# Interleaving DVE's correction of one MLP 2 chunk with the numerator steps of a later chunk

## The chip, the core and the metric

The kernel runs on one core of a Trainium2 chip. The engines of the core are named as the profile names them: PE (TensorE, matmuls; PEld are its weight loads), DVE (VectorE), ACT (ScalarE), POOL (GpSimd) and SP (SyncE, which only issues DMAs here). Each has its own instruction queue and works through it in order; semaphores are the only link between them. The metric is device time of one execution in microseconds (us), the median of several.

## What is computed

```python
# taps: 8 heads, 7 taps; softmax over the taps, then a causal sum over 7 rows of x
w = exp(weight_gen - max(weight_gen)); w = w / (sum(w) + 1e-9)
x = einsum('bshk,bskhg->bshg', w, last 7 rows of x)      # 8192 tokens x 192
# MLP 1
h = x @ moe_w_in                                          # 192 -> 2048
x = (h - tanh(h)) @ moe_w_out                             # 2048 -> 192
# MLP 2: a rational function instead of h - tanh(h)
h = x @ moe2_w_in
P = a[0] + a[1]*h + a[2]*h**2 + a[3]*h**3
Q = 1 + |b[0]|*|h| + |b[1]|*h**2
out = (P / (Q + 1e-6)) @ moe2_w_out
```

All in float32.

## The kernel before

Tokens are worked in 16 blocks of 512, the 2048 hidden units in 16 chunks of 128, so one chunk is a tile of 128 partitions x 512 tokens. `body(n)` is one step of the pipeline: MLP 1 of block n and MLP 2 of block n-1, each cut into two halves of 8 chunks. A step runs: MLP 1 up matmuls of 8 chunks, then 8 chunks of MLP 2 with the MLP 1 down matmuls beside them, and both once more. So each of the 16 blocks has two halves of MLP 2, 32 in all; beside 30 of them MLP 1 of the next block runs, beside the last block's two there is none. The order on each engine is written out by hand; nothing else schedules.

PE, in one half of MLP 2 (index cc from 0 to 7), does for each cc: five up matmuls of MLP 2's chunk cc into bank `hid[:, cc % 2]` (L387 to L391), five down matmuls of MLP 1 (L395 to L399), and from cc = 3 on the eight down matmuls of MLP 2's chunk cc-3 (L407, in `down2_chunk`). Those wait for `g2_ready` of their chunk. The up matmuls from cc = 2 on wait for `num_ready` of chunk cc-2, which says that its bank has been used up. In the following half's MLP 1 part, up chunks 0 and 1 wait for `num_ready` of MLP 2's last two chunks, up chunks 2 and 3 for their `g2_ready`, and the down matmuls of the last three chunks stand between them.

For one chunk of MLP 2, ACT reads the bank three times (L344 starts the numerator in `num`, L347 the quadratic term in `quad`, L348 the linear term in `lin`, with `hid2_read` at the end). POOL adds `lin` to `quad` (L265). ACT then takes logarithm and exponential (L357, L369) to get a first reciprocal of Q into bank `hid[:, 2 + c % 2]` (`rec_ready`). ACT's order is: the three reads of chunk cc, then logarithm and exponential of chunk cc-1. From the fourth on, each exponential waits for `g2_ready` of the chunk two before, which used the same bank; and L347 waits for `g2_ready` of the chunk four before.

DVE does two things for a chunk. The numerator steps are L579 (`num` times h) and L581 (plus a coefficient, times h; `num_ready`). The function `newton` corrects the reciprocal and applies it, in three steps: L527 (Q times the reciprocal, into `quad`; `newton_done`), L530 (numerator plus a[0], times the reciprocal, into the bank; `scaled_done`), and L534, which waits for both and writes the finished activation into `num` (`g2_ready`). In a half, DVE runs `newton` of chunk c-2 and then the numerator steps of chunk c. The last two chunks' `newton` follow in the next MLP 1 part, one ahead of each of the first two L547 (the subtraction h - tanh(h)).

In the trace, `num`, `quad` and `lin` are all one tensor, `work`, so every one of these steps reads as work<-work.

Of the kernel before, what the change touches and what calls it, by code (L numbers as in the profile page):

```python
# [8 lines left out]
ALU = mybir.AluOpType  # L9
# [10 lines left out]
S_SLOTS = 6  # L20
W_SLOTS = 4
A_SLOTS = 4
Q0 = 1.0 + 1e-6
# [4 lines left out]
def taps_mlp_mlp_kernel(nc, x, weight_gen, w_in1, w_out1, w_in2, w_out2, a, b, out):  # L28
# [8 lines left out]
    NC = F // P  # L37
# [12 lines left out]
    with ExitStack() as ctx:  # L50
        def sb(name, shape, dt=F32):
            return ctx.enter_context(nc.sbuf_tensor(name, shape, dt))

        def sem(name):
# [11 lines left out]
        neg = sb("neg", [P, 8])  # L66
# [22 lines left out]
        num, quad, lin = (work[:, 0:S_SLOTS, :], work[:, S_SLOTS:S_SLOTS + W_SLOTS, :],  # L89
                          work[:, S_SLOTS + W_SLOTS:, :])  # L90
# [4 lines left out]
        hid = ctx.enter_context(nc.psum_tensor("hid", [P, 4, 512], F32))  # L95
# [17 lines left out]
        hid2_ready, hid2_read, q_ready, ln_done, rec_ready = map(  # L113
            sem, ("hid2_ready", "hid2_read", "q_ready", "ln_done", "rec_ready"))
        s2_done, num_ready, newton_done, scaled_done, g2_ready, down2_done, res_ready = map(
            sem, ("s2_done", "num_ready", "newton_done", "scaled_done", "g2_ready", "down2_done", "res_ready"))
# [16 lines left out]
        def known(n, low, high):  # L133
            return not isinstance(n, int) or low <= n < high

        def has1(blk):
            return known(blk, 0, NB)

        def has2(blk):
            return known(blk, 0, NB)  # L140
# [40 lines left out]
        def weight_low(eng, i, raw):  # L181
            eng.wait_ge(up_hi_ready[i], 2)
            eng.tensor_tensor(up_lo[i][:, :], raw[:, 0, :], up_hi[i][:, :].bitcast(F32),
                              ALU.subtract).then_inc(up_ready[i], 1)

        def weight_tail_low(eng, i, raw):
            eng.wait_ge(up_hi_ready[i], 1)
            eng.tensor_tensor(up_tail_lo[i][:, :], raw[:, 1, :], up_tail_hi[i][:, :].bitcast(F32),
                              ALU.subtract).then_inc(up_ready[i], 1)
# [276 lines left out]
        def _(dve):  # L466
# [7 lines left out]
            def taps_centre(blk):  # L474
                dve.wait_ge(taps_in, 16 * blk + 16)
                nc.vector.tensor_reduce(tap_stat[:, 0, :], taps[:, :, :], AX.X, ALU.max).then_inc(tap_step, 1)
                dve.wait_ge(tap_step, 2 * blk + 1)
                nc.vector.tensor_tensor(taps[:, :, :], taps[:, :, :],
                                        tap_stat[:, 0, :].unsqueeze(2).to_broadcast([P, TPB * H, K]),
                                        ALU.subtract).then_inc(tap_step, 1)  # L480

            def taps_scale(blk):
                dve.wait_ge(tap_exp, blk + 1)
                nc.vector.tensor_reduce(tap_stat[:, 1, :], taps[:, :, :], AX.X, ALU.add).then_inc(tap_norm, 1)
                dve.wait_ge(tap_norm, 3 * blk + 1)
                nc.vector.tensor_scalar(tap_stat[:, 2, :], tap_stat[:, 1, :], 1e-9, None, ALU.add).then_inc(tap_norm, 1)
                dve.wait_ge(tap_norm, 3 * blk + 2)
                nc.vector.reciprocal(tap_stat[:, 1, :], tap_stat[:, 2, :]).then_inc(tap_norm, 1)
                dve.wait_ge(tap_norm, 3 * blk + 3)
                nc.vector.tensor_tensor(taps[:, :, :], taps[:, :, :],  # L490
                                        tap_stat[:, 1, :].unsqueeze(2).to_broadcast([P, TPB * H, K]),
                                        ALU.mult).then_inc(taps_ready, 1)
# [26 lines left out]
            nc.vector.tensor_tensor(down1_tail[:, :, D1:2 * D1], raw_down[:, :, P:D],  # L519
                                    down1_tail[:, :, 0:D1].bitcast(F32), ALU.subtract).then_inc(down1_ready, 1)  # L520

            def newton(blk, c):

                j = blk * NC + c
                q, s, r = quad[:, c % W_SLOTS, :], num[:, c % S_SLOTS, :], hid[:, 2 + c % 2, :]
                dve.wait_ge(rec_ready, j + 1)
                nc.vector.scalar_tensor_tensor(out=q, in0=q, scalar=Q0, in1=r, op0=ALU.add,  # L527
                                               op1=ALU.mult).then_inc(newton_done, 1)
                dve.wait_ge(num_ready, j + 1)
                nc.vector.scalar_tensor_tensor(out=r, in0=s, scalar=neg[:, 0:1], in1=r, op0=ALU.add,  # L530
                                               op1=ALU.mult).then_inc(scaled_done, 1)
                dve.wait_ge(newton_done, j + 1)
                dve.wait_ge(scaled_done, j + 1)
                nc.vector.scalar_tensor_tensor(out=s, in0=q, scalar=-2.0, in1=r, op0=ALU.add,  # L534
                                               op1=ALU.mult).then_inc(g2_ready, 1)

            def body(n):
                for half in range(2):
                    left = n - 2 if half == 0 else n - 1
                    left_c = NC if half == 0 else HALF  # L540
                    for cc in range(HALF):
                        if has2(left) and cc < 2:
                            newton(left, left_c - 2 + cc)
                        if has1(n):
                            i = n * NC + half * HALF + cc
                            dve.wait_ge(tanh_ready, i + 1)
                            nc.vector.tensor_tensor(g1[:, cc % G_SLOTS, :], hid[:, cc % 4, :], g1[:, cc % G_SLOTS, :],  # L547
                                                    ALU.subtract).then_inc(g1_ready, 1)
                        if half == 0 and has2(n - 1):
                            if cc == 3:  # L550
                                dve.wait_ge(split2_hi, 2 * n - 1)
                                nc.vector.tensor_tensor(in_lo[1][:, :], acc1[:, 0, :], in_hi[1][:, :].bitcast(F32),
                                                        ALU.subtract)
                                dve.wait_ge(split2_hi, 2 * n)
                                nc.vector.tensor_tensor(mid_tail[:, 1, :], acc1[0:D1, 1, :], mid_tail[:, 0, :],
                                                        ALU.add).then_inc(mid_sum, 1)
                            if cc == 5:
                                dve.wait_ge(mid_cast, n)
                                nc.vector.tensor_tensor(in_tail[1][D1:P, :], mid_tail[:, 1, :],  # L559
                                                        in_tail[1][0:D1, :].bitcast(F32),  # L560
                                                        ALU.subtract).then_inc(in2_ready, 1)
                        if isinstance(n, int) and n == 0 and half == 0 and cc == 3:
                            taps_centre(1)
                        if half == 1 and known(n, 0, NB - 2) and cc == 5:
                            taps_centre(n + 2)
                    if isinstance(n, int) and n == 0 and half == 0:
                        taps_scale(1)
                        weight_tail_low(nc.vector, 1, raw_up)
                        weight_low(nc.vector, 1, raw_up)
                        mix(nc.vector, 1)  # L570
                    for cc in range(HALF):
                        c = half * HALF + cc
                        if has2(n - 1):
                            j = (n - 1) * NC + c
                            if cc >= 2:
                                newton(n - 1, c - 2)
                            h, s = hid[:, cc % 2, :], num[:, c % S_SLOTS, :]
                            dve.wait_ge(hid2_read, j + 1)
                            nc.vector.tensor_tensor(s, s, h, ALU.mult).then_inc(s2_done, 1)  # L579
                            dve.wait_ge(s2_done, j + 1)  # L580
                            nc.vector.scalar_tensor_tensor(out=s, in0=s, scalar=neg[:, 1:2], in1=h,  # L581
                                                           op0=ALU.add, op1=ALU.mult).then_inc(num_ready, 1)
                        if half == 1 and cc == 0:
                            if has1(n + 1):
                                input_low(n + 1)
                        if half == 1 and cc == 1 and known(n, 0, NB - 2):
                            taps_scale(n + 2)

            iterations(dve, body)


# [20 lines left out]
```

## Time and profile before

| | |
|---|---|
| Time, median of 3 runs | 1456.74 us (1456.34 to 1456.78) |
| The profiled execution | 1456.5 us, span of the core 1454.7 us |
| Busy share of the span | PE 89%, ACT 86%, DVE 80%, POOL 68% |
| Mean granted clock of PE | 0.992 of full speed |
| Instructions | 20302 |
| DMA | 31.57 MB, mean 22 GB/s |

The span is the time from the first to the last instruction in the trace; the rest of the profiled execution's time lies around it. A timeline row of the trace reads: start (us from the span's start), duration, engine, line, operation, result <- operands, shapes, how many such instructions are merged in the row (x1), and in brackets how long the engine stood idle ahead of it and which instruction released it.

### The profile page before, as it was taken

The page shows a single profiled execution, that of the slowest core. Times are in us where ns is not written, and L with a number is a line of the kernel's source. Part 1 is how long each engine was busy: PE and PEld are TensorE (multiplying, and loading weights), DVE is VectorE, ACT ScalarE, POOL GpSimd, SP SyncE. Part 2 cuts the span into 40 slices and gives each one's busy share as a digit, 9 for nine tenths or more (in the row PEclk, how much of TensorE's full clock was granted, in tenths as well). Part 3 has the DMA queues.
Part 4 walks back from the last instruction along what each step waited for, and adds up shares of the span by engine and source line. Part 5 has one row for each costly group of instructions (what it writes and reads, how often), then busy time and mean ns, then how long its engine had stood idle before and what let it go on. Part 6 is the DMA issues. An engine that isn't in the chain of part 4 may idle for free.

```text
span 1454.7 us, 20302 instructions
## 1 busy us (share of the span) xinstructions
PE 1295.5 (89%) x6016; PEld 1065.2 (73%) x6016; DVE 1163.6 (80%) x1752; ACT 1256.0 (86%) x1974; POOL 982.7 (68%) x716
## 2 busy tenths in 40 slices
PE   1789999999999999999999999999999999999876
PEld 1568777777877777777777877777787777777754
DVE  7757888778888777888777788777788877788877
ACT  3568999989899898989989899998989989898877
POOL 5487686767768676676867768776776867654422
PEclk9899999999999999999999999999999999999999
DMA  7300010000000000000000001000000000000000
GB/s 190 103 1 31 1 34 9 11 30 11 30 0 11 30 11 30 11 30 0 11 30 11 30 0 41 0 11 30 11 30 0 11 30 11 1 12 1 1 11 12
DMA packets 12256, 31.57 MB, mean 22 GB/s; under 512 B 1220, under 2 KB 7490, under 8 KB 11712
## 3 DMA queue, kind: packets, MB, share of 16 engines
q1 hardware_dynamic: 11936, 31.19, 6.9%
q8 instruction: 15, 0.25, 0.1%
q14 instruction: 17, 0.14, 0.0%
q10 hardware_dynamic: 288, 0.00, 0.0%
HBM read 24.89 MB, written 6.29 MB: 21 GB/s over the span
## 4 chain that ended last, share of the span: by engine, by line
DVE 45%; PE 23%; issue 16%; ACT 11%; POOL 2%; DMA 1%; DVEq 0%; ACTq 0%; SPq 0%; POOLq 0%
DVE work L579 10%; DVE work L581 9%; DVE hid L530 9%; DVE work L527 8%; PE acc L407 7%; PE hid L387 3%; DVE work L534 3%; PE hid L388 3%; PE hid L391 3%; PE hid L389 3%; PE hid L390 3%; DVE in_tail L559 2%; DVE g L547 2%; ACT L353 2%; POOL g_lo L258 2%
## 5 line engine op out<-in xcount | busy, mean ns | idle before, releaser
L265 POOL TENSOR_TENSOR work<-work 128x512 f32<-128x512 f32 x256 | 331.3, 1294 | 232.3 <-ACT work L348 228.3
L258 POOL TENSOR_TENSOR g_lo<-g,g_hi 128x512 fp32r<-128x512 f32 x256 | 335.5, 1322 | 217.7 <-ACT g_hi L315 217.2
L407 PE MATMUL acc<-down,work 128*128 128x192 f32 x2048 | 380.6, 329 | 40.9 <-DVE work L534 40.9
L407 PEld LDWEIGHTS acc<-down,work 128*128 128x128 f32 x2048 | 343.9, 190 | 78.3 <-DVE work L534 43.4
L387 PE MATMUL hid<-in_hi,up_hi 128*128 128x512 f32 x512 | 247.8, 484 | 90.0 <-DVE work L581 54.4
L547 DVE TENSOR_TENSOR g<-hid,g 128x512 f32<-128x512 f32 x256 | 170.5, 685 | 108.1 <-ACT g L309 107.7
L579 DVE TENSOR_TENSOR work<-work,hid 128x512 f32<-128x512 f32 x256 | 174.5, 682 | 100.5 <-ACT work L348 100.1
L309 ACT ACTIVATE g<-hid 128x512 f32<-128x512 f32 x256 | 150.1, 598 | 84.8 <-PE hid L391 53.1
L344 ACT ACTIVATE work<-hid,neg 128x512 f32<-128x512 f32 x256 | 196.6, 768 | 13.9 <-PE hid L391 12.0
L389 PE MATMUL hid<-in_hi,up_lo 128*128 128x512 f32 x512 | 204.7, 400 | 0.0
L388 PE MATMUL hid<-in_lo,up_hi 128*128 128x512 f32 x512 | 204.5, 399 | 0.0
L390 PE MATMUL hid<-in_tail,up_tail_hi 128*128 128x512 f32 x512 | 203.9, 398 | 0.0
L391 PE MATMUL hid<-in_tail,up_tail_lo 128*128 128x512 f32 x512 | 203.6, 398 | 0.0
L315 ACT CAST g_hi<-g 128x512 fp32r<-128x512 f32 x256 | 157.0, 616 | 53.1 <-DVE g L547 53.1
L387 PEld LDWEIGHTS hid<-in_hi,up_hi 128*128 128x128 f32 x512 | 97.4, 190 | 142.2 <-DVE work L581 88.4
L534 DVE SCALAR_TENSOR_TENSOR work<-work,hid 128x512 f32<-128x512 f32 x256 | 176.3, 688 | 28.3
L581 DVE SCALAR_TENSOR_TENSOR work<-work,neg,hid 128x512 f32<-128x512 f32 x256 | 191.4, 748 | 9.1
L527 DVE SCALAR_TENSOR_TENSOR work<-work,hid 128x512 f32<-128x512 f32 x256 | 174.3, 681 | 24.5 <-ACT hid L369 24.5
L530 DVE SCALAR_TENSOR_TENSOR hid<-work,neg,hid 128x512 f32<-128x512 f32 x256 | 191.7, 749 | 0.0
L357 ACT ACTIVATE work<-work,biases 128x512 f32<-128x512 f32 x256 | 185.4, 724 | 2.7
L369 ACT ACTIVATE hid<-work,biases 128x512 f32<-128x512 f32 x256 | 177.3, 692 | 8.3
L348 ACT ACTIVATE work<-hid,absb 128x512 f32<-128x512 f32 x256 | 175.6, 686 | 0.0
(76 smaller groups left out, 1990.5 us busy)
## 6 DMA issues: line engine op xcount, KB each, us to landing
x_rows<-in_x SPq DMA_DIRECT2D x14, 960.0 KB
out<-res SPq DMA_DIRECT2D x16, 384.0 KB, 2.3
work<-in_moe_w_in SPq DMA_DIRECT2D x2, 1024.0 KB, 11.9
work<-in_moe_w_in SPq DMA_DIRECT2D x4, 512.0 KB, 13.0
taps<-in_weight_gen SPq DMA_DIRECT2D x16, 112.0 KB, 2.0
work<-in_moe_w_out SPq DMA_DIRECT2D x1, 1536.0 KB, 19.6
down<-in_moe_w_out SPq DMA_DIRECT2D x1, 1536.0 KB, 9.4
x_rows<-in_x SPq DMA_DIRECT2D x1, 768.0 KB
```

The costliest lines, as they stand in the source:

```text
L258: nc.gpsimd.tensor_tensor(g1_lo[:, cc, :], g1[:, cc % G_SLOTS, :], g1_hi[:, cc, :].bitcast(F32), ALU.subtract).then_inc(lo1_ready, 1)
L265: nc.gpsimd.tensor_tensor(quad[:, jj % W_SLOTS, :], quad[:, jj % W_SLOTS, :], lin[:, jj % A_SLOTS, :], ALU.add).then_inc(q_ready, 1)
L387: nc.tensor.matmul(h, up_hi[i][:, f], in_hi[i][:, :], start=True, stop=False)
L388: nc.tensor.matmul(h, up_hi[i][:, f], in_lo[i][:, :], start=False, stop=False)
L389: nc.tensor.matmul(h, up_lo[i][:, f], in_hi[i][:, :], start=False, stop=False)
L390: nc.tensor.matmul(h, up_tail_hi[i][:, f], in_tail[i][:, :], start=False, stop=False)
L391: nc.tensor.matmul(h, up_tail_lo[i][:, f], in_tail[i][:, :], start=False, stop=True).then_inc(done, 1)
L407: mm = nc.tensor.matmul(acc2[:, t // 2, t % 2 * D:(t % 2 + 1) * D], acts[:, t * P:(t + 1) * P], down2[:, c, :], start=(c == 0 and t % 2 == ...
L527: nc.vector.scalar_tensor_tensor(out=q, in0=q, scalar=Q0, in1=r, op0=ALU.add, op1=ALU.mult).then_inc(newton_done, 1)
L530: nc.vector.scalar_tensor_tensor(out=r, in0=s, scalar=neg[:, 0:1], in1=r, op0=ALU.add, op1=ALU.mult).then_inc(scaled_done, 1)
L579: nc.vector.tensor_tensor(s, s, h, ALU.mult).then_inc(s2_done, 1)
L581: nc.vector.scalar_tensor_tensor(out=s, in0=s, scalar=neg[:, 1:2], in1=h, op0=ALU.add, op1=ALU.mult).then_inc(num_ready, 1)
```

## The change

`newton` is split into its three steps: `quotient` (L527 before, L525 after), `scaled` (L530, L532 after) and `corrected` (L534, L538 after). In each half, from the third chunk on, they no longer stand one behind the other ahead of the numerator steps of chunk c (L579 and L581 before, L586 and L590 after); the five instructions now alternate. The last two chunks' steps keep their order. The semaphores and what each instruction waits for stay as they were.

```diff
--- before.py
+++ after.py
@@ -519,19 +519,24 @@
             nc.vector.tensor_tensor(down1_tail[:, :, D1:2 * D1], raw_down[:, :, P:D],
                                     down1_tail[:, :, 0:D1].bitcast(F32), ALU.subtract).then_inc(down1_ready, 1)
 
-            def newton(blk, c):
-
-                j = blk * NC + c
-                q, s, r = quad[:, c % W_SLOTS, :], num[:, c % S_SLOTS, :], hid[:, 2 + c % 2, :]
-                dve.wait_ge(rec_ready, j + 1)
-                nc.vector.scalar_tensor_tensor(out=q, in0=q, scalar=Q0, in1=r, op0=ALU.add,
+            def quotient(blk, c):
+                dve.wait_ge(rec_ready, blk * NC + c + 1)
+                q = quad[:, c % W_SLOTS, :]
+                nc.vector.scalar_tensor_tensor(out=q, in0=q, scalar=Q0, in1=hid[:, 2 + c % 2, :], op0=ALU.add,
                                                op1=ALU.mult).then_inc(newton_done, 1)
-                dve.wait_ge(num_ready, j + 1)
-                nc.vector.scalar_tensor_tensor(out=r, in0=s, scalar=neg[:, 0:1], in1=r, op0=ALU.add,
-                                               op1=ALU.mult).then_inc(scaled_done, 1)
-                dve.wait_ge(newton_done, j + 1)
-                dve.wait_ge(scaled_done, j + 1)
-                nc.vector.scalar_tensor_tensor(out=s, in0=q, scalar=-2.0, in1=r, op0=ALU.add,
+
+            def scaled(blk, c):
+
+                dve.wait_ge(num_ready, blk * NC + c + 1)
+                r = hid[:, 2 + c % 2, :]
+                nc.vector.scalar_tensor_tensor(out=r, in0=num[:, c % S_SLOTS, :], scalar=neg[:, 0:1], in1=r,
+                                               op0=ALU.add, op1=ALU.mult).then_inc(scaled_done, 1)
+
+            def corrected(blk, c):
+                dve.wait_ge(newton_done, blk * NC + c + 1)
+                dve.wait_ge(scaled_done, blk * NC + c + 1)
+                nc.vector.scalar_tensor_tensor(out=num[:, c % S_SLOTS, :], in0=quad[:, c % W_SLOTS, :], scalar=-2.0,
+                                               in1=hid[:, 2 + c % 2, :], op0=ALU.add,
                                                op1=ALU.mult).then_inc(g2_ready, 1)
 
             def body(n):
@@ -540,7 +545,9 @@
                     left_c = NC if half == 0 else HALF
                     for cc in range(HALF):
                         if has2(left) and cc < 2:
-                            newton(left, left_c - 2 + cc)
+                            quotient(left, left_c - 2 + cc)
+                            scaled(left, left_c - 2 + cc)
+                            corrected(left, left_c - 2 + cc)
                         if has1(n):
                             i = n * NC + half * HALF + cc
                             dve.wait_ge(tanh_ready, i + 1)
@@ -573,13 +580,17 @@
                         if has2(n - 1):
                             j = (n - 1) * NC + c
                             if cc >= 2:
-                                newton(n - 1, c - 2)
+                                quotient(n - 1, c - 2)
                             h, s = hid[:, cc % 2, :], num[:, c % S_SLOTS, :]
                             dve.wait_ge(hid2_read, j + 1)
                             nc.vector.tensor_tensor(s, s, h, ALU.mult).then_inc(s2_done, 1)
+                            if cc >= 2:
+                                scaled(n - 1, c - 2)
                             dve.wait_ge(s2_done, j + 1)
                             nc.vector.scalar_tensor_tensor(out=s, in0=s, scalar=neg[:, 1:2], in1=h,
                                                            op0=ALU.add, op1=ALU.mult).then_inc(num_ready, 1)
+                            if cc >= 2:
+                                corrected(n - 1, c - 2)
                         if half == 1 and cc == 0:
                             if has1(n + 1):
                                 input_low(n + 1)
```

The first place is DVE's order at the start of a half: the numerator steps of chunk 1, then the first pass. A row is line, operation, result <- operands, shape, and what it waits for. Before:

```order
L579 TENSOR_TENSOR work<-work,hid 128x512 [waits hid2_read]
L581 SCALAR_TENSOR_TENSOR work<-work,neg,hid 128x512 [waits s2_done]
L527 SCALAR_TENSOR_TENSOR work<-work,hid 128x512 [waits rec_ready]
L530 SCALAR_TENSOR_TENSOR hid<-work,neg,hid 128x512 [waits num_ready]
L534 SCALAR_TENSOR_TENSOR work<-work,hid 128x512 [waits scaled_done,newton_done]
L579 TENSOR_TENSOR work<-work,hid 128x512 [waits hid2_read]
L581 SCALAR_TENSOR_TENSOR work<-work,neg,hid 128x512 [waits s2_done]
```

After:

```order
L586 TENSOR_TENSOR work<-work,hid 128x512 [waits hid2_read]
L590 SCALAR_TENSOR_TENSOR work<-work,neg,hid 128x512 [waits s2_done]
L525 SCALAR_TENSOR_TENSOR work<-work,hid 128x512 [waits rec_ready]
L586 TENSOR_TENSOR work<-work,hid 128x512 [waits hid2_read]
L532 SCALAR_TENSOR_TENSOR hid<-work,neg,hid 128x512 [waits num_ready]
L590 SCALAR_TENSOR_TENSOR work<-work,neg,hid 128x512 [waits s2_done]
L538 SCALAR_TENSOR_TENSOR work<-work,hid 128x512 [waits scaled_done,newton_done]
```

The two later steps of chunk 0's correction (waiting for num_ready and for scaled_done, newton_done) stood ahead of the numerator step of chunk 2 that waits for hid2_read, and now stand behind it.

The second place is the end of the half: the last pass, then the correction of the second last chunk and the first subtraction of MLP 1 (`g<-hid,g`). Before:

```order
L527 SCALAR_TENSOR_TENSOR work<-work,hid 128x512 [waits rec_ready]
L530 SCALAR_TENSOR_TENSOR hid<-work,neg,hid 128x512 [waits num_ready]
L534 SCALAR_TENSOR_TENSOR work<-work,hid 128x512 [waits scaled_done,newton_done]
L579 TENSOR_TENSOR work<-work,hid 128x512 [waits hid2_read]
L581 SCALAR_TENSOR_TENSOR work<-work,neg,hid 128x512 [waits s2_done]
L527 SCALAR_TENSOR_TENSOR work<-work,hid 128x512 [waits rec_ready]
L530 SCALAR_TENSOR_TENSOR hid<-work,neg,hid 128x512 [waits num_ready]
L534 SCALAR_TENSOR_TENSOR work<-work,hid 128x512 [waits scaled_done,newton_done]
L547 TENSOR_TENSOR g<-hid,g 128x512 [waits tanh_ready]
```

After:

```order
L525 SCALAR_TENSOR_TENSOR work<-work,hid 128x512 [waits rec_ready]
L586 TENSOR_TENSOR work<-work,hid 128x512 [waits hid2_read]
L532 SCALAR_TENSOR_TENSOR hid<-work,neg,hid 128x512 [waits num_ready]
L590 SCALAR_TENSOR_TENSOR work<-work,neg,hid 128x512 [waits s2_done]
L538 SCALAR_TENSOR_TENSOR work<-work,hid 128x512 [waits scaled_done,newton_done]
L525 SCALAR_TENSOR_TENSOR work<-work,hid 128x512 [waits rec_ready]
L532 SCALAR_TENSOR_TENSOR hid<-work,neg,hid 128x512 [waits num_ready]
L538 SCALAR_TENSOR_TENSOR work<-work,hid 128x512 [waits scaled_done,newton_done]
L554 TENSOR_TENSOR g<-hid,g 128x512 [waits tanh_ready]
```

Only the last pass is reordered; the correction of the second last chunk and the subtraction stand where they stood. The rows of PE, ACT and SP are the same in both programs, and POOL's too but for line numbers.

## Rows read from the trace of the kernel before

**Rows 1.** Waits of PE, 95 to 1350 us: in total, times, longest.

```profile
PE hid L387 <- DVE work L581: 48.6, 71, 1.2
PE acc L407 <- DVE work L534: 22.2, 29, 0.8
```

**Rows 2.** Timeline of DVE, the first pass of one half.

```profile
710.38 0.69 DVE L527 SCALAR_TENSOR_TENSOR work<-work,hid 128x512 f32<-128x512 f32 x1 [1.29 <-ACT hid L369]
710.99 0.75 DVE L530 SCALAR_TENSOR_TENSOR hid<-work,neg,hid 128x512 f32<-128x512 f32 x1
711.85 0.69 DVE L534 SCALAR_TENSOR_TENSOR work<-work,hid 128x512 f32<-128x512 f32 x1
712.45 0.68 DVE L579 TENSOR_TENSOR work<-work,hid 128x512 f32<-128x512 f32 x1
713.17 0.75 DVE L581 SCALAR_TENSOR_TENSOR work<-work,neg,hid 128x512 f32<-128x512 f32 x1
713.83 0.68 DVE L527 SCALAR_TENSOR_TENSOR work<-work,hid 128x512 f32<-128x512 f32 x1
```

**Rows 3.** Timeline of ACT there: first exponential, reads of chunk 2.

```profile
709.66 0.69 ACT L369 ACTIVATE hid<-work,biases 128x512 f32<-128x512 f32 x1
710.29 0.77 ACT L344 ACTIVATE work<-hid,neg 128x512 f32<-128x512 f32 x1
...
711.52 0.68 ACT L348 ACTIVATE work<-hid,absb 128x512 f32<-128x512 f32 x1
```

**Rows 4.** Timeline of PE, the same half and the MLP 1 part behind it.

```profile
711.54 0.40 PE L399 MATMUL acc<-g_lo,down_tail 128*128 128x512 f32 x1
712.68 1.54 PE L407 MATMUL acc<-down,work 128*128 128x192 f32 x8 [0.74 <-DVE work L534]
713.97 0.50 PE L387 MATMUL hid<-in_hi,up_hi 128*128 128x512 f32 x1
...
728.49 0.53 PE L387 MATMUL hid<-in_hi,up_hi 128*128 128x512 f32 x1
...
731.18 0.50 PE L387 MATMUL hid<-in_hi,up_hi 128*128 128x512 f32 x1 [1.23 <-DVE work L581]
...
733.61 0.53 PE L387 MATMUL hid<-in_hi,up_hi 128*128 128x512 f32 x1
...
736.08 0.53 PE L387 MATMUL hid<-in_hi,up_hi 128*128 128x512 f32 x1
```

**Rows 5.** Timeline of ACT, end of that half: last exponential, first tanhs.

```profile
730.45 0.69 ACT L369 ACTIVATE hid<-work,biases 128x512 f32<-128x512 f32 x1
...
732.45 1.09 ACT L309 ACTIVATE g<-hid 128x512 f32<-128x512 f32 x2
...
735.11 0.60 ACT L309 ACTIVATE g<-hid 128x512 f32<-128x512 f32 x1 [0.67 <-PE hid L391]
```

**Rows 6.** Timeline of DVE there: the last correction's third step.

```profile
735.16 0.69 DVE L534 SCALAR_TENSOR_TENSOR work<-work,hid 128x512 f32<-128x512 f32 x1
```

**Rows 7.** Timeline of ACT and PE, start of the next half.

```profile
754.70 0.68 ACT L348 ACTIVATE work<-hid,absb 128x512 f32<-128x512 f32 x1
...
755.77 1.57 PE L407 MATMUL acc<-down,work 128*128 128x192 f32 x8 [0.81 <-DVE work L534]
```

**Rows 8.** Timeline of PE: three long pauses.

```profile
96.97 0.47 PE L387 MATMUL hid<-in_hi,up_hi 128*128 128x512 f32 x1 [2.71 <-DVE in_tail L559]
...
1387.34 0.50 PE L387 MATMUL hid<-in_hi,up_hi 128*128 128x512 f32 x1 [2.36 <-DVE work L581]
...
1409.82 1.57 PE L407 MATMUL acc<-down,work 128*128 128x192 f32 x8 [1.88 <-DVE work L534]
```

**Rows 9.** Windows behind them: stretch, length, PE busy, granted clock, DMA share, GB/s.

```profile
97.00:102.00 5.00, 5.00 (x15) 0.66 0.01 3
1387.00:1392.00 5.00, 4.32 (x10) 0.66 0.00 0
...
1409.00:1412.00 3.00, 1.57 (x8) 1.00 0.00 0
```

## Prediction

> **What bounds the kernel now.** I read the page first: no engine is busy all the time, TensorE (PE) comes nearest (the table above). So I asked for whom PE waits, block by block. Between 95 and 1350 us its two longest waits are both for DVE: 48.6 us for L581 (71 times) and 22.2 us for L534 (29 times) [rows 1]. L581 writes the numerator of an MLP 2 chunk and with it frees a `hid` bank for PE's next up matmuls; L534 finishes a chunk and releases PE's down matmuls. Both come once or twice per half, so I read the timeline of one half (chunks 0 to 7 of MLP 2, then chunks 8 to 15 of MLP 1), engine by engine.
>
> In that half DVE, once started at 710.38, runs without a gap: one pass over L527, L530, L534, L579, L581 takes 713.83 - 710.38 = 3.45 us [rows 2]. PE needs 3.63 us per chunk in the middle ((728.49 - 713.97) / 4), so there PE sets the pace, and DVE only at two places: at the start, where the first down matmuls wait 0.74 us at 712.68, and at the end, where up chunk 9 (the second of the next MLP 1 part) waits 1.23 us at 731.18 [rows 4].
>
> **What the change does.** No instruction is added or removed, and PE, ACT, POOL and SP keep their orders. Of each three-step correction of chunk c-2 the second and third step now stand behind the first numerator step (L579, in the new file L586) of chunk c. That happens for 6 chunks of each half, in 32 halves (16 blocks).
>
> *What it saves.* Inside a pass, a step whose operand is just being written starts late: L530 to L534 is 0.86 us and L579 to L581 0.72, while L527 to L530 is 0.61, L534 to L579 0.60 and L581 to L527 0.66 [rows 2]. In the new order no step follows its own producer. With the pitch of a free L579 taken as 0.60 and of a free L530 and L581 as 0.66, a pass is 0.61 + 0.60 + 0.66 + 0.66 + 0.60 = 3.13 us, 0.32 less, some 60 us of DVE time over 192 passes. The trace has no free L579 or L530; the other end is no saving at all (0.72 and 0.86). I take the saving, since all three pairs without a pending result in rows 2 show it. The Trainium skill says otherwise (VectorE: DVE Perf Modes, section "The DRAIN you can't avoid"): the flush behind a Vector operation can't be skipped by leaving out semaphores (eight copies took 13.88 us with and without), though it adds that an operation which isn't held starts earlier. The first half of that would leave the pass at 3.45 us; the rows with 0.61 beside 0.86 speak against it. It is a rival below.
>
> *What it adds: a wait.* L579 of chunk c waits until ACT has read that chunk's bank (L348). Before, the whole correction of c-2 stood ahead of that wait; now two steps of it, and everything else on DVE, queue behind it. At the start of a half ACT is the late one: it delivers the reciprocal of chunk 0 at 710.35, and then needs three more activations, 710.29 to 711.52 + 0.68 = 712.20, before L579 of chunk 2 may start [rows 3]. Before, L530 and L534 of chunk 0 ran in that gap and ended at 711.85 + 0.69 = 712.54 [rows 2]. Now L579 starts at 712.23 (0.03 after its releaser, as in L527's row: 710.38 after 710.35), then L530, L581, L534 follow: L534 ends 0.60 + 0.66 + 0.66 + 0.69 = 2.61 us later, at 714.84. PE sees it 0.14 later (712.68 after 712.54), at 714.98: **the down matmuls of chunk 0 start 2.30 us later**, and PE, which ended at 711.54 + 0.40 = 711.94, stands still for 3.04 us instead of 0.74 [rows 4].
>
> *Is it given back within the half?* PE goes in order, so up chunk 4 starts 1.29 us after (713.97 - 712.68), at 716.27. From there a new loop closes: up chunk c, ACT's first read 1.50 us after its start (735.11 after 733.61 [rows 4, 5]), ACT's three reads 1.91 us (710.29 to 712.20 [rows 3]), 0.03, DVE's 2.61 to the end of L534 of chunk c-2, 0.14, that chunk's down matmuls 1.29, up chunk c+2. That is 7.48 us for two chunks; PE's own work is 7.26. So nothing is made up; each round loses 0.2 us more. Up chunk 6 starts at 723.75, up chunk 8 (the first of the next MLP 1 part) at 731.23 instead of 728.49, 2.74 us late.
>
> *The end of the half.* Up chunk 7 starts at 723.75 + 3.63 = 727.38, ACT has read it 1.50 + 1.91 later at 730.79, L579 of chunk 7 starts at 730.82, L581 ends 0.60 + 0.66 + 0.75 = 2.01 later, at 732.83. So the 1.23 us wait at 731.18 almost goes: up chunk 8 is done on PE at about 732.5. But L534 of chunk 5 ends only at 730.82 + 2.61 = 733.43, and ACT's last exponential (L369, chunk 7) needs its bank. It ran at 730.45 [rows 5], and now runs at 733.46, 3.01 us later. The table load and the first tanh come 2.00 us behind it (732.45, now 735.46), and DVE, which has that chunk's subtraction ahead of the correction of chunk 7, ended L534 3.40 us after that tanh (735.16 + 0.69 = 735.85 [rows 6]), now at 738.86. Up chunk 11, which needs that bank, moves from 736.08 to 739.00: **2.9 us per half**. Behind it PE ran without waiting, so MLP 1 has no slack to give back, and the next half starts 2.9 us late. The second half of a block is alike: ACT's third read of its third chunk ends at 754.70 + 0.68 = 755.38, so the down matmuls move from 755.77 to 755.38 + 0.03 + 2.61 + 0.14 = 758.16, 2.4 us [rows 7]. I count 2.9 us for all 32 halves, the last block's too, which have the same DVE order: **93 us**.
>
> *PE's clock.* PE's pause at 711.94 grows to 3.04 us. In this trace the pauses of 2.71 and 2.36 us were both followed by a stretch at half the granted clock (1.2 instead of 2.4 GHz; a mean of 0.66 over 5 us), while one of 1.88 us was followed by 1.00 [rows 8, 9] (another about as long did bring a drop). Each such stretch costs up to 5 x 0.34 = 1.7 us of matmul time. It would fall on the first down matmuls and on up chunk 4, which are in the loop above, so most of it moves the half; I take 1.35 of the 1.7. How far the clock follows from a pause's length I can't tell from so few rows, so I count it for three halves of four: 24 x 1.35 = **32 us**. Its bounds are 0 and 32 x 1.7 = 54 us.
>
> *Sum.* The profiled execution took 1456.5 us (span 1454.7 and 1.8 around it), 0.2 under the median of the runs shown. 1456.5 + 93 + 32 = 1581.5, so about 1582 us, 8.6% slower.
>
> **The rivals.**
> - *The clock holds* (a drop in at most 8 of 32 halves): 1456.5 + 93 = 1550, with 8 drops 1561. For it: PE starts again with dense work each time. Against it: the two longer pauses that the trace has were both followed by a drop. Chance 0.20.
> - *The passes get no shorter*: L530 and L581 keep pitches of 0.86 and 0.66 behind a L579 of 0.72, so L534 of chunk c-2 ends 2.93 us after L579 of chunk c instead of 2.61. That 0.32 counts four times per half (chunks 0, 2, 4 and 5 in the steps above): 1.28 x 32 = 41 us more, 1623 us. Against it stand the pairs at 0.61 in rows 2. It is what the first half of that section would give. Chance 0.08.
> - *Faster*: the added wait is covered, because ACT has read chunk 2 before DVE comes to it, and the shorter passes take away the 1.23 us at the end of each half: 1456.5 - 32 x 1.23 = 1417 us. It is decided where L348 of chunk 2 ends: by about 711.0 (L527's start and its 0.61) the new order would delay nothing. The row has 712.20, because ACT loads its table and does chunk 0's logarithm and exponential ahead of it, and that order isn't touched. Chance 0.03.
> - *No change*: the later down matmuls use up only time in which PE would have waited. PE's waits are 1.23 + 0.74 us in such a half, less than the 2.9 that come on. Chance 0.02.
>
> **How the numbers follow.** The forecast (clock drops in 9 to 32 halves, passes shortened) has 0.62 and spans 1561 to 1604. The remaining 0.05 is for steps I have sized wrongly, in equal parts above and below. The lower end of the range reaches under the case of the steady clock to 1542 (2.7 us per half instead of 2.9), the upper to 1612, between full drops and the passes that don't shrink; outside lie about half of the latter, the two cases that aren't slower, and the mis-sized ones. Differences up to 0.2% (2.9 us) can't be told from no change here; all cases but two are slower by far more: slower 0.95, same 0.02, faster 0.03.
>
> **What the new profile would show.** Right: PE's wait at the first down matmuls of a half (L407 on DVE's third step, L538) near 3 us, 32 times; granted clock 0.5 for a few us behind most of them; DVE's second step (L532) 0.60 behind L586; DVE waiting on ACT L348 in every other pass; the wait on the numerator (L590) at the half's end down to some 0.4 us; PE waiting at up chunk 3 of the MLP 1 part; a block of some 94 us instead of 86. Wrong: DVE passes still without a gap, down matmuls of chunk 0 at the old distance from the first chunk's up matmuls, or a longer pass.

## The result, and the profile after

The changed kernel takes 1580.5 us (median of 4 runs, 1579.47 to 1581.38) against 1456.57 us before: the ratio is 1.0851, with a 95% interval from 1.0832 to 1.0869. It is 8.5% slower; about 1582 us, 8.6% slower, was predicted. The profiled execution has a span of 1579.6 us, 124.9 more than before.

The page of the changed kernel, part 1, with busy time, share and instructions:

```profile
span 1579.6 us, 20302 instructions
## 1 busy us (share of the span) xinstructions
PE 1349.3 (85%) x6016; PEld 1091.6 (69%) x6016; DVE 1145.0 (72%) x1752; ACT 1260.3 (80%) x1974; POOL 984.0 (62%) x716
```

The instructions are as many as before. PE is busy 54 us longer with the same matmuls, most of it its clock (below); all else is waiting. Its waits over the same part of the program, 95 to 1470 us (in total, times, longest), answer to [rows 1]:

```profile
PE acc L407 <- DVE work L538: 88.8, 29, 3.1
PE hid L387 <- DVE work L590: 24.4, 73, 1.0
...
PE hid L387 <- DVE work L538: 19.9, 29, 0.7
```

The wait for a half's first down matmuls has gone from 22.2 to 88.8 us, once per half and 3.1 us long. The wait for the numerator (L590, before L581), which the alternation shortens, has fallen from 48.6 to 24.4. A third row, which wasn't among the long waits before, is that of MLP 1's up chunk 3 for the corrected last chunk.

DVE in the half that answers to [rows 2], with ACT's reads of chunk 2 there (timeline, both engines):

```profile
767.00 0.76 ACT L344 ACTIVATE work<-hid,neg 128x512 f32<-128x512 f32 x1
...
768.23 0.68 ACT L348 ACTIVATE work<-hid,absb 128x512 f32<-128x512 f32 x1
```

```profile
767.09 0.69 DVE L525 SCALAR_TENSOR_TENSOR work<-work,hid 128x512 f32<-128x512 f32 x1 [1.29 <-ACT hid L369]
768.95 0.69 DVE L586 TENSOR_TENSOR work<-work,hid 128x512 f32<-128x512 f32 x1 [1.16 <-ACT work L348]
769.55 0.75 DVE L532 SCALAR_TENSOR_TENSOR hid<-work,neg,hid 128x512 f32<-128x512 f32 x1
770.21 0.74 DVE L590 SCALAR_TENSOR_TENSOR work<-work,neg,hid 128x512 f32<-128x512 f32 x1
770.87 0.68 DVE L538 SCALAR_TENSOR_TENSOR work<-work,hid 128x512 f32<-128x512 f32 x1
771.47 0.68 DVE L525 SCALAR_TENSOR_TENSOR work<-work,hid 128x512 f32<-128x512 f32 x1
772.13 0.69 DVE L586 TENSOR_TENSOR work<-work,hid 128x512 f32<-128x512 f32 x1
```

ACT's rows keep their distances of [rows 3]; DVE stands still for 1.16 us ahead of L586, and the second and third step of chunk 0's correction stand behind it. From L586 on no distance is longer than 0.66 us.

PE in that half, the first of its block, and in the next one, the second, where the clock held (timeline; idle time ahead in brackets), answers to [rows 4] and [rows 7]:

```profile
768.26 0.40 PE L399 MATMUL acc<-g_lo,down_tail 128*128 128x512 f32 x1
771.70 1.69 PE L407 MATMUL acc<-down,work 128*128 128x192 f32 x8 [3.04 <-DVE work L538]
772.94 0.87 PE L387 MATMUL hid<-in_hi,up_hi 128*128 128x512 f32 x1
...
819.08 1.57 PE L407 MATMUL acc<-down,work 128*128 128x192 f32 x8 [3.10 <-DVE work L538]
820.35 0.53 PE L387 MATMUL hid<-in_hi,up_hi 128*128 128x512 f32 x1
...
827.74 0.53 PE L387 MATMUL hid<-in_hi,up_hi 128*128 128x512 f32 x1
...
835.14 0.53 PE L387 MATMUL hid<-in_hi,up_hi 128*128 128x512 f32 x1
...
836.91 0.50 PE L387 MATMUL hid<-in_hi,up_hi 128*128 128x512 f32 x1 [0.30 <-DVE work L590]
...
842.98 0.51 PE L387 MATMUL hid<-in_hi,up_hi 128*128 128x512 f32 x1 [0.68 <-DVE work L538]
```

PE's weights for a chunk's down matmuls are what L538 writes, so PE can also wait for it when it loads them. In the second half it does so at the down matmuls of chunk 2:

```profile
826.47 1.27 PEld L407 LDWEIGHTS acc<-down,work 128*128 128x128 f32 x8 [0.29 <-DVE work L538]
```

The windows behind these two pauses (stretch, length, PE busy, granted clock, DMA share, GB/s):

```profile
773.00:774.00 1.00, 1.00 (x4) 0.50 0.00 0
774.00:775.00 1.00, 1.00 (x4) 0.50 0.00 0
775.00:776.00 1.00, 1.00 (x4) 0.50 0.00 0
...
818.00:825.00 7.00, 5.92 (x30) 1.00 0.00 0
```

The first pause is followed by the lower of PE's two clock levels (1.2 instead of 2.4 GHz), the second is not. The end of MLP 2's input for a block (L566, once per block) shows what that makes of a block; the chain that ended last has it with start and duration:

```profile
756.60 1.75 DVE in_tail L566
849.79 1.75 DVE in_tail L566
944.63 1.75 DVE in_tail L566
```

The same mark before:

```profile
613.69 1.75 DVE in_tail L559
...
699.89 1.75 DVE in_tail L559
```

One block takes 93.2 us, the next 94.8; before, 86.2. The shorter one has one stretch at the low clock, the longer one two. In windows of 1 us I count 23 such stretches in the 28 halves between the first and the fifteenth L566, which all have MLP 1's work beside them. At the end of the program (from 1493 us on) 10.2 us of full clock are lost where it was 5.1 before (from 1377 us on).

The five halves without a drop had pauses of 3.03 to 3.11 us, the others of 2.89 to 3.11, so the length doesn't decide. But they aren't scattered: they come at 348, 584, 819, 1054 and 1243 us, and between them the low clock starts a little later behind each pause than behind the one before. The duration of the first down matmuls shows it, in the four halves ahead of the one at 819.08, the last of which stands above with 1.69 us:

```profile
629.44 2.82 PE L407 MATMUL acc<-down,work 128*128 128x192 f32 x8 [3.11 <-DVE work L538]
...
676.87 2.42 PE L407 MATMUL acc<-down,work 128*128 128x192 f32 x8 [3.04 <-DVE work L538]
...
724.30 2.13 PE L407 MATMUL acc<-down,work 128*128 128x192 f32 x8 [3.11 <-DVE work L538]
```

Behind a half without a drop the series starts again. So whether a drop follows goes with when the pause comes; what sets that is not shown.

### The profile page after: what moved, and what is told of

Its sections match the earlier page's. It is cut to its first block, busy times and chain, and to the rows that moved or that the text cites. A ratio compares the mean times of both kernels' runs of the same rounds, so it can differ in the third digit from the quotient of the medians.

```text
span 1579.6 us, 20302 instructions
## 1 busy us (share of the span) xinstructions
PE 1349.3 (85%) x6016; PEld 1091.6 (69%) x6016; DVE 1145.0 (72%) x1752; ACT 1260.3 (80%) x1974; POOL 984.0 (62%) x716
## 4 chain that ended last, share of the span: by engine, by line
PE 42%; ACT 19%; DVE 19%; issue 16%; POOL 2%; DMA 1%; SPq 0%; ACTq 0%; DVEq 0%; POOLq 0%
PE acc L407 15%; ACT work L344 5%; PE hid L387 4%; DVE work L538 4%; DVE hid L532 4%; ACT work L348 4%; PE hid L388 4%; PE hid L389 4%; PE hid L391 4%; PE hid L390 4%; ACT work L347 3%; DVE work L586 3%; DVE g L554 2%; ACT g L309 2%; PE acc L395 2%
## 5 line engine op out<-in xcount | busy, mean ns | idle before, releaser
L407 PE MATMUL acc<-down,work 128*128 128x192 f32 x2048 | 406.2, 344 | 114.5 <-DVE work L538 114.5
L407 PEld LDWEIGHTS acc<-down,work 128*128 128x128 f32 x2048 | 353.1, 197 | 164.5 <-DVE work L538 100.8
L586 DVE TENSOR_TENSOR work<-work,hid 128x512 f32<-128x512 f32 x256 | 176.1, 688 | 255.4 <-ACT work L348 255.0
L387 PE MATMUL hid<-in_hi,up_hi 128*128 128x512 f32 x512 | 254.9, 498 | 89.0 <-DVE work L590 29.9
L388 PE MATMUL hid<-in_lo,up_hi 128*128 128x512 f32 x512 | 209.0, 408 | 0.0
L389 PE MATMUL hid<-in_hi,up_lo 128*128 128x512 f32 x512 | 208.3, 407 | 0.0
L390 PE MATMUL hid<-in_tail,up_tail_hi 128*128 128x512 f32 x512 | 207.1, 405 | 0.0
L387 PEld LDWEIGHTS hid<-in_hi,up_hi 128*128 128x128 f32 x512 | 100.6, 196 | 152.6 <-DVE work L590 63.4
L525 DVE SCALAR_TENSOR_TENSOR work<-work,hid 128x512 f32<-128x512 f32 x256 | 174.2, 680 | 24.5 <-ACT hid L369 24.5
L590 DVE SCALAR_TENSOR_TENSOR work<-work,neg,hid 128x512 f32<-128x512 f32 x256 | 190.2, 743 | 2.3
L532 DVE SCALAR_TENSOR_TENSOR hid<-work,neg,hid 128x512 f32<-128x512 f32 x256 | 191.8, 749 | 0.0
L538 DVE SCALAR_TENSOR_TENSOR work<-work,hid 128x512 f32<-128x512 f32 x256 | 174.5, 681 | 6.7
L348 ACT ACTIVATE work<-hid,absb 128x512 f32<-128x512 f32 x256 | 175.8, 687 | 0.0
```

The source lines that it names most:

```text
L348: nc.scalar.activation(lin[:, jj % A_SLOTS, :], h, ACT.Abs, scale=absb[:, 0:1]).then_inc(hid2_read, 1)
L387: nc.tensor.matmul(h, up_hi[i][:, f], in_hi[i][:, :], start=True, stop=False)
L388: nc.tensor.matmul(h, up_hi[i][:, f], in_lo[i][:, :], start=False, stop=False)
L389: nc.tensor.matmul(h, up_lo[i][:, f], in_hi[i][:, :], start=False, stop=False)
L390: nc.tensor.matmul(h, up_tail_hi[i][:, f], in_tail[i][:, :], start=False, stop=False)
L407: mm = nc.tensor.matmul(acc2[:, t // 2, t % 2 * D:(t % 2 + 1) * D], acts[:, t * P:(t + 1) * P], down2[:, c, :], start=(c == 0 and t % 2 == ...
```

## The experiments

Theory A is that of the prediction: the second and third step of a correction queue behind DVE's wait for ACT's reads, PE stands still at the first down matmuls, the loop through PE, ACT and DVE keeps the delay, and the long pause costs PE its clock. The rivals: every interleaved pass costs alike (B), or only the first pass matters (C). All ratios are to runs of the kernel before on the same chip. The diffs are against the changed kernel and in a shorter form with the same effect.

### Only the first pass back in the old order

```diff
                             if cc >= 2:
                                 quotient(n - 1, c - 2)
+                                if cc == 2:
+                                    scaled(n - 1, c - 2)
+                                    corrected(n - 1, c - 2)
...
-                            if cc >= 2:
+                            if cc > 2:
                                 scaled(n - 1, c - 2)
```

(and likewise for `corrected`)

> Only the first pass of each half (chunk 0's correction with chunk 2's numerator) goes back to the old order; the other five passes stay interleaved. Theory A (the steps queue behind DVE's wait for ACT's reads; the loop through PE, ACT and DVE then keeps the delay; a pause of 3 us also costs PE its clock): the second pass now meets the same wait, the reads of chunk 3 end about 3.2 us after those of chunk 2, so chunk 1's third step ends near 718.0 of the old time instead of 716.0, PE pauses about 1.6 us instead of 3.0, the half still ends about 2.4 us late, but the granted clock hardly drops any more: 1457 + 32 x 2.4 = about 1535 us (1520 to 1548). Theory B (each interleaved pass costs the same, 124 / 6 = 21 us): about 1560 us. Theory C (only the first pass matters): about 1457 us or a little less.

Measured: 1529.2 us, ratio 1.0491 (1.0474 to 1.0509), mean clock 0.988. PE at the first two groups of down matmuls of a half (timeline):

```profile
652.92 1.54 PE L407 MATMUL acc<-down,work 128*128 128x192 f32 x8 [0.72 <-DVE work L538]
658.31 1.57 PE L407 MATMUL acc<-down,work 128*128 128x192 f32 x8 [1.52 <-DVE work L538]
```

The first group is back at its old wait; the second now has the pause. A pause of 1.5 us brings the clock down in no steady block. The cost moved on to the next pass and shrank by 51 us, most of it the clock (35 us, below). That excludes C; B is 30 us off.

### Only the first pass in the new order

```diff
-                            if cc >= 2:
+                            if cc == 2:
                                 scaled(n - 1, c - 2)
```

(and likewise for `corrected`; for cc above 2 both stand behind `quotient`)

> Only the first pass of each half is interleaved; the other five passes keep the old order. Theory A: down matmuls of chunk 0 still 2.3 us late, pause of 3 us, clock drops as often as in the changed kernel (some 24 of 32 halves); behind it the half follows PE and ACT, and ends about 2.2 us late: 1457 + 32 x 2.2 + 24 x 1.5 = about 1563 us (1550 to 1575). Theory B (each pass costs the same): 1457 + 21 = about 1478 us.

Measured: 1567.7 us (1560.65 to 1582.26), ratio 1.0778 (1.0710 to 1.0845), mean clock 0.953. One of six passes brings 110 of the 124 us; B falls. But not all of the 110 us is the wait: two of this kernel's blocks (from 471.5 and 935.7 us on) have no low stretch and take 90.3 us, so the wait of the first pass costs (90.3 - 86.2) / 2 = 2.0 us per half, and the rest is clock. Theory A had 2.2 for the wait; for the clock it had 24 stretches of 1.5 us in 32 halves, where the 28 steady halves have 20, of which 11 are about twice as long. That the sum came within 5 us is partly luck. PE at the first down matmuls of two halves, and the granted clock around them:

```profile
248.75 1.79 PE L407 MATMUL acc<-down,work 128*128 128x192 f32 x8 [3.11 <-DVE work L538]
...
295.43 2.90 PE L407 MATMUL acc<-down,work 128*128 128x192 f32 x8 [3.03 <-DVE work L538]
```

```profile
293.00:302.00 9.00, 6.57 (x19) 0.62 0.00 0
247.00:255.00 8.00, 6.25 (x24) 0.79 0.01 3
```

Around 248 the low clock costs 8 x 0.21 = 1.7 us of full clock, around 295 it is 9 x 0.38 = 3.4: there it had already fallen in the pause, and the down matmuls took 2.90 us. Such double stretches stand in 11 of this kernel's halves with MLP 1 beside them and in none of the changed kernel's; that its runs lie 22 us apart may go with it. What makes a stretch long stays open.

### The second step back ahead of the wait

```diff
                             if cc >= 2:
                                 quotient(n - 1, c - 2)
+                                scaled(n - 1, c - 2)
                             h, s = hid[:, cc % 2, :], num[:, c % S_SLOTS, :]
                             dve.wait_ge(hid2_read, j + 1)
                             nc.vector.tensor_tensor(s, s, h, ALU.mult).then_inc(s2_done, 1)
                             if cc >= 2:
-                                scaled(n - 1, c - 2)
+                                corrected(n - 1, c - 2)
                             dve.wait_ge(s2_done, j + 1)
...
-                            if cc >= 2:
-                                corrected(n - 1, c - 2)
```

> In all six passes the second step of the correction goes back ahead of the wait for ACT's reads; only the third step stays behind the first numerator step. No step follows its own producer, so a pass is as short as in the changed kernel. Theory A: at the start of a half the third step ends 0.60 + 0.69 us after the first numerator step, at 713.5 of the old time: down matmuls 1.0 us late instead of 2.3, pause 1.7 us, no clock drops; the loop through PE, ACT and DVE is 6.2 us for two chunks and no longer holds PE at 7.26; the half ends about 0.8 us late: 1457 + 32 x 0.8 = about 1482 us (1468 to 1500). If any step behind the wait costs as much as both (the rival): 1540 us or more.

Measured: 1479.5 us, ratio 1.0153 (1.0129 to 1.0177), mean clock 0.989. PE at the first down matmuls and at MLP 1's up chunk 3:

```profile
723.21 1.54 PE L407 MATMUL acc<-down,work 128*128 128x192 f32 x8 [1.72 <-DVE work L538]
...
746.39 0.50 PE L387 MATMUL hid<-in_hi,up_hi 128*128 128x512 f32 x1 [0.36 <-DVE work L538]
```

The pause is 1.72 us as worked out, 1.0 more than before. One step instead of two behind the wait costs 22 us instead of 124: what counts is how much of the correction stands behind it, and whether the clock falls behind the pause. It fell once in the 28 steady halves here, behind a pause of 1.80 us at 327 us, where no drop was expected.

### The pause filled with matmuls that add zero

```diff
+        zero = sb("zero", [P, P], F32R)
...
+                        if has1(n) and has2(n - 1) and cc == LAG2:
+                            for _ in range(FILL):
+                                nc.tensor.matmul(acc1[:, 0, :], zero[:, :], g1_hi[:, cc, :], start=False, stop=False)
                         if has2(n - 1) and cc >= LAG2:
                             down2_chunk(n - 1, c - LAG2)
```

(`FILL` is 10; POOL sets the tile to zero at the start)

> The changed kernel, with ten more matmuls of an all-zero weight tile into MLP 1's sum ahead of the first MLP 2 down matmuls of each of the 30 halves that have MLP 1 beside them (2.35 us of PE work in the 3 us pause; the sums stay what they were). Theory A: the pause shrinks below 1 us, the granted clock stays up, nothing else moves, so the 23 drops in these halves (1.6 us each, from blocks of 94.8 against 93.2 us) go away: about 1580 - 37 = 1543 us (1535 to 1552). If the clock costs nothing there (rival): 1580 us. If the added work delays PE: above 1580, up to 1580 + 30 x 2.35 = 1650 us.

Measured: 1544.3 us, ratio 1.0599 (1.0581 to 1.0616), mean clock 0.990; 36.2 us less than the changed kernel, by adding work. PE there, and the marks of two blocks from the chain:

```profile
748.80 2.45 PE L466 MATMUL acc<-g_hi,zero 128*128 128x512 f32 x10
752.03 1.54 PE L411 MATMUL acc<-down,work 128*128 128x192 f32 x8 [0.77 <-DVE work L545]
```

```profile
645.29 1.75 DVE in_tail L573
736.92 1.75 DVE in_tail L573
```

DVE's late step still releases the down matmuls; only the clock is different. Every steady block is now 91.6 us, so this kernel also gives the price of the wait without the clock: 91.63 - 86.20 = 5.43 us per block, 2.7 per half.

### Alternating only where no data is late, and the ends of the halves

The first of these three keeps the old order in the first two passes and moves only `corrected` behind the first numerator step in the last four. The second leaves all passes as before and alternates the corrections of a half's last two chunks with each other and with the first subtraction:

```diff
-                        if has2(left) and cc < 2:
-                            quotient(left, left_c - 2 + cc)
-                            scaled(left, left_c - 2 + cc)
-                            corrected(left, left_c - 2 + cc)
+                        if has2(left) and cc == 0:
+                            quotient(left, left_c - 2)
+                            scaled(left, left_c - 2)
+                            quotient(left, left_c - 1)
+                            corrected(left, left_c - 2)
+                            scaled(left, left_c - 1)
                         if has1(n):
...
+                        if has2(left) and cc == 0:
+                            corrected(left, left_c - 1)
```

The third has both.

> Old order for the first two passes of a half; in the last four only the third step of the correction goes behind the first numerator step. Theory A: there ACT's reads are done when DVE comes to them (chunk 4 at 718.58 of the old time, DVE ready at 718.54; later chunks earlier still), third steps end ahead of PE's need, so nothing waits; the passes are 3.13 us, the last numerator ends at 730.3 instead of 731.1 and PE's 1.23 us wait there shrinks to 0.5; but ACT's tanh, paced by ACT itself, and chunk 7's correction behind its subtraction stay, so only 0.2 us per half comes through: 1457 - 32 x 0.2 = about 1451 us (1445 to 1457). Rival (shorter passes are gained in full, 4 x 0.32 per half): 1457 - 41 = 1416 us. Rival (alternating costs time wherever it stands): above 1460 us.

> All six passes in the old order; only the corrections of a half's last two chunks are alternated with each other and with the first subtraction of MLP 1, where no step waits for late data. Theory A: chunk 7's third step ends 0.4 us earlier, chunk 6's 0.4 later, the first subtraction 1.0 later; the last numerator still holds PE at 731.18: within 0.3 us per half, 1452 to 1462 us.

> The two together: passes as in the first kernel of this group, ends as in the second. Theory A: the last numerator ends at 730.3, chunk 7's third step at 734.6 instead of 735.85, so the last up matmuls that wait for MLP 2's banks start at 735.3 instead of 736.1: 1457 - 32 x 0.75 = about 1433 us (1426 to 1444), faster than both kernels. If MLP 1's own chain through ACT and POOL bounds that part (rival): no better than the first kernel alone, about 1451 us.

Measured: the first 1446.4 us, ratio 0.9932 (0.9918 to 0.9945); the second 1455.3 us, 0.9993 (0.9984 to 1.0002), no change; both together 1427.9 us, 0.9800 (0.9787 to 0.9813). Alternation costs 8.5% where data is late. A smaller one (the third step alone moves) wins 0.7% in the passes where it is not, and with the end of the half unlocked 2.0%, the fastest of all kernels here. What the full alternation would do in these four passes alone was not run. In the version with both, DVE's last pass from its second step on and the end of the half, and PE's up chunks 8 to 11 behind it:

```profile
713.43 0.75 DVE L532 SCALAR_TENSOR_TENSOR hid<-work,neg,hid 128x512 f32<-128x512 f32 x1
714.31 0.69 DVE L594 TENSOR_TENSOR work<-work,hid 128x512 f32<-128x512 f32 x1
714.92 0.68 DVE L538 SCALAR_TENSOR_TENSOR work<-work,hid 128x512 f32<-128x512 f32 x1
715.51 0.74 DVE L600 SCALAR_TENSOR_TENSOR work<-work,neg,hid 128x512 f32<-128x512 f32 x1
...
719.88 0.67 DVE L538 SCALAR_TENSOR_TENSOR work<-work,hid 128x512 f32<-128x512 f32 x1
```

```profile
714.48 0.53 PE L387 MATMUL hid<-in_hi,up_hi 128*128 128x512 f32 x1
716.31 0.50 PE L387 MATMUL hid<-in_hi,up_hi 128*128 128x512 f32 x1 [0.36 <-DVE work L600]
718.76 0.51 PE L387 MATMUL hid<-in_hi,up_hi 128*128 128x512 f32 x1
721.20 0.53 PE L387 MATMUL hid<-in_hi,up_hi 128*128 128x512 f32 x1
```

From up chunk 8 to 11 are 721.20 - 714.48 = 6.72 us, in [rows 4] 736.08 - 728.49 = 7.59: 0.87 us per half, 26 us over the 30 halves with MLP 1 beside them, of 28 in all. Neither half of the edit has it alone: with the old ends, chunk 7's correction holds up chunk 11 (0.37 us in this half of the first kernel); with the old passes, the last numerator holds up chunk 9 (1.22 us in the second).

## Why the prediction was right

- *The late step.* From L525 of chunk 0 to the first down matmuls are 771.70 - 767.09 = 4.61 us, before 712.68 - 710.38 = 2.30: 2.31 us later, 2.30 predicted; the pause is 3.04 us, 3.04 predicted. The order experiments show that this place is the cause: with the first pass alone alternated the pause is there, and with it alone back in the old order it is gone from there.
- *The shorter pass.* Four of the five distances came out as taken: 0.60 from L586 to L532, 0.66 to L590, 0.66 to L538, 0.60 to L525. The fifth, L525 to L586, is 772.13 - 771.47 = 0.66 where DVE has nothing to wait for, 0.61 was taken; so a pass is 3.18 us, not 3.13. By the first half of the Trainium skill's section (VectorE: DVE Perf Modes, "The DRAIN you can't avoid") the distances behind L586 and L532 would have stayed at 0.72 and 0.86, as the rival had it; the measurement goes with its second half, an operation that isn't held starts earlier. The gain was real and idle: DVE is busy 1145.0 us instead of 1163.6 and waits 255.0 us for ACT's L348 instead of 100.1. It waits so in five of a half's six passes, not in every other one as I wrote: in that second half 1.17, 1.01, 0.44, 0.56 and 0.43 us.
- *Nothing is given back in the half.* True, but the loop was over-sized, and it hardly is what keeps the delay. Two chunks took 827.74 - 820.35 = 7.39 us where 7.48 was worked out: PE loads its weights 0.05 after L538 ends (826.47 after 825.74 + 0.68 in DVE's timeline); I had 0.14 for that step. PE's own work is 7.26, so even without the loop it could not have caught up; with only the first pass alternated, where the other passes have the old order, 2.0 us per half stay. In the second half up chunk 8 comes 835.14 - 819.08 = 16.06 us after the down matmuls; before, it came 771.67 - 755.77 = 15.90 after them [rows 7]:

```profile
771.67 0.53 PE L387 MATMUL hid<-in_hi,up_hi 128*128 128x512 f32 x1
```

  I had 0.44 for that growth (in the first half) and it is 0.16. A half cost 2.7 us (the kernel with the filled pause), not 2.9.
- *The end of the half.* The wait on the numerator fell to 0.30, as expected, and up chunk 11 took over with 0.68, released by L538: the place that was named.
- *The clock.* 24 stretches of 32 at 1.35 us were counted. Between the first and the fifteenth L566 are 23 of 28, and they cost 34.97 us: the changed kernel needs 1414.97 - 96.29 = 1318.68 us there, the one with the filled pause 1377.82 - 94.11 = 1283.71, so 1.52 each (by the blocks, 93.2 against 91.63, 1.57). The sum of that term (32 us) was too small by about 3, and the filling shows it as a cause: 36.2 us came back.
- *The sum.* The wait made 14 x 5.43 = 76 us over the fourteen blocks between those marks, the clock 35, the two halves behind them 4.9, the last block's two halves, with the clock in them, 7.8, the start 1.2: 124.9 us, the difference of the spans. The prediction had 93 + 32 = 125. That it agrees to 1.5 us is partly luck, for two errors cancel: the wait was sized 7% too high per half, the clock 9% too low.

Open is what sets the regular series in which 23 of 28 halves with like pauses had a drop and five had none.

## What to carry to other kernels

Before two dependent chains on one in-order engine are alternated, look at what the second chain waits for: everything of the first chain that is put behind that wait inherits it, and here the saved 0.3 us per pass was DVE's to keep while PE paid 2.3 us per half and then its clock. One independent instruction between a producer and its reader is enough for the short distance, so alternate as little as that takes, and only in passes whose data is already there. When a late engine makes a busy one pause, read the granted clock behind the pause too.

## What was unexpected of the hardware

A pause near 3 us does not always bring the clock down (23 of 28 halves), and the misses come in a regular series and not by the pause's length. In the kernel with only the first pass alternated the low stretch was twice as long in 11 halves (3.4 instead of 1.7 us of full clock lost). Of the shorter pauses, 28 of 1.6 to 1.8 us brought one drop (the second step back ahead of the wait). Ten matmuls of 0.24 us with a zero weight tile in the pause kept the clock up in every steady block, so on this kernel useless work was worth 36 us.
